# One TensorE loop written out in part, the sigmoid table loaded elsewhere, and new orders around chunks 0 and 1 of the last stage

**Profile.** One profiled execution on the slowest core, in us unless ns is written; L12 is line 12 of the kernel. 1 busy time (PEld: TensorE's weight loads), 2 busy tenths in 40 slices (PEclk: granted clock), 3 DMA queues, 4 the chain that ended last, 5 costly groups with the idle time before them and its releaser, 6 DMA issues.

```text
span 357.2 us, 6808 instructions
## 1 busy us (share of the span) xinstructions
PE 340.5 (95%) x2568; PEld 306.5 (86%) x2568; DVE 231.5 (65%) x508; ACT 176.5 (49%) x300; POOL 73.1 (20%) x65
## 2 busy tenths in 40 slices
PE   6999999769999999999999999999999699999997
PEld 6887888659989989899899898998988587999986
DVE  6778899894482854836719357285380599988910
ACT  2333555422363835636547357173550889757322
POOL 3623899872000000000000000000400670000000
PEclk9999999998999999999999999999999999999999
DMA  7999999557048385493773946936311540101112
GB/s 200 424 412 407 412 412 359 183 165 263 16 181 287 122 274 195 178 353 119 272 251 118 334 140 240 336 124 234 117 33 44 139 125 22 59 31 59 60 53 97
DMA packets 31146, 70.11 MB, mean 196 GB/s; under 512 B 2704, under 2 KB 3216, under 8 KB 30608
## 3 DMA queue, kind: packets, MB, share of 16 engines
q1 hardware_dynamic: 26192, 59.25, 45.8%
q0 software_dynamic: 1920, 6.29, 5.4%
q10 hardware_dynamic: 3008, 4.22, 3.2%
HBM read 55.08 MB, written 14.68 MB: 195 GB/s over the span
## 4 chain that ended last, share of the span: by engine, by line
PE 81%; DMA 7%; DVE 5%; ACT 3%; issue 2%; POOL 1%; ACTq 0%; SPq 0%; POOLq 0%
PE bank L1188 78%; DMA qkv_sb<-qkv 7%; PE bank L1337 2%; PE bank L1440 1%; ACT w_sp L724 1%; DVE scores_sb L870 1%; DVE bank L917 1%; DVE member_rank L915 1%; POOL k_scaled L482 1%; ACT gate L738 1%; ACT x_all L748 1%; DVE hold L914 0%; DVE slot_f L927 0%; DVE x_sp L942 0%; PE bank L1384 0%
## 5 line engine op out<-in xcount | busy, mean ns | idle before, releaser
L1188 PE MATMUL bank<-w_sp,h_sp 128*128 128x512 f32 (+1 forms) x480 | 107.3, 381 | 0.0
L1188 PEld LDWEIGHTS bank<-w_sp,h_sp 128*128 128x128 f32 x480 | 86.4, 188 | 16.8
L1188 PE MATMUL bank<-x_sp,w_sp 128*128 128x256 f32 x768 | 93.8, 283 | 0.1
L1188 PEld LDWEIGHTS bank<-x_sp,w_sp 128*128 128x128 f32 x768 | 93.2, 192 | 0.8 <-issue 0.3
L955 DVE TENSOR_TENSOR w_sp<-w_raw,w_sp 128x1024 fp32r<-128x1024 f32 x60 | 70.8, 1222 | 12.5 <-ACT w_sp L601 12.2
L601 ACT ACTIVATE w_sp<-w_raw 128x1024 fp32r<-128x1024 f32 x68 | 68.6, 1057 | 13.7 <-PE bank L1188 13.7
L1035 DVE SCALAR_TENSOR_TENSOR h_sp<-bank,h_sp 128x512 fp32r<-128x512 f32 x32 | 22.1, 690 | 62.9 <-ACT h_sp L641 61.9
L641 ACT ACTIVATE h_sp<-bank 128x512 fp32r<-128x512 f32 x32 | 19.1, 598 | 47.3 <-PE bank L1188 47.3
L544 POOL DMA_INDIRECT x_all<-y_slots,early_u x3 | 3.9, 1288 | 170.4 <-DMA y_slots<-y_out 169.8
L1188 PE MATMUL bank<-w_sp 128*128 128x384 f32 x192 | 35.4, 338 | 3.0 <-ACT w_sp L724 2.8
L1188 PEld LDWEIGHTS bank<-w_sp 128*128 128x128 f32 x192 | 33.4, 188 | 4.7 <-issue 3.4
(11 more groups left out here) (140 smaller groups left out, 384.8 us busy)
## 6 DMA issues: line engine op xcount, KB each, us to landing
w_raw<-w SPq DMA_DIRECT2D x32, 1024.0 KB, 5.4
qkv_sb<-qkv SPq DMA_DIRECT2D x22, 512.0 KB, 12.8
x_slots<-zeros SPq DMA_DIRECT2D x4, 1024.0 KB, 14.9
x_in<-x_slots SPq DMA_DIRECT2D x7, 512.0 KB, 6.7
y_slots<-y_out ACTq DMA_DIRECT2D x7, 512.0 KB, 5.3
out<-x_in SPq DMA_DIRECT2D x11, 256.0 KB, 2.0
w_raw<-w_val SPq DMA_DIRECT2D x1, 1024.0 KB, 5.2
w_raw<-w_out SPq DMA_DIRECT2D x1, 1024.0 KB, 6.8
```

What stands on the lines that cost most here:

```text
L1188: return nc.tensor.matmul(o, lhsT, rhs, start=start, stop=stop, skip_group_check=free)
```

**Timings so far.**

| what | value |
|---|---|
| time, median of 3 (lowest to highest) | 358.95 us (358.54 to 360.78) |
| profiled execution | 359.05 us |
| its span, first to last instruction | 357.2 us |
| TensorE busy | 340.5 us, 95% of the span |
| VectorE, ScalarE busy | 231.5 us (65%), 176.5 us (49%) |
| granted TensorE clock | 0.995 of full speed |
| last row tile of the last expert transposed into chunk 0 | from 276.2 us of the span |

**Computes.**

```python
# stage 2: every token b, s has one expert e and a probability p[e]
h = np.maximum(x[b, s] @ w1[e], 0.0)          # 512 -> 1024
out[b, s] = p[e] * (h @ w2[e])                # 1024 -> 512
# stage 3: on x = out, 2 x 768 rows of 512
xp = np.concatenate([np.zeros((B, K - 1, D)), x], axis=1)
for k in range(K):                            # K = 5
    gate_pre += conv_w[k][None, None, :] * xp[:, k:k + S, :]
gate = 1.0 / (1.0 + np.exp(-gate_pre))
val = x @ w_val
return gate * val @ w_out
```

**Change tried.** TensorE's loop over experts runs over 3 to 6; experts 1 and 2 are written out with the same instructions. The loops of the other engines are as before. The one-element sigmoid that makes ScalarE load its sigmoid table moves from behind the experts to the last expert, ahead of the copies of that expert's result. `scale_y(2)` and `scale_y(3)` are taken out of ScalarE's old places: chunk 2 is scaled by VectorE, chunk 3 by ScalarE behind `high_yT(2)`. On ScalarE `high_prod(0, 0..1)` and `keep_yT(1)` come before `sigmoid(0, 2..3)`, and chunk 1 is written out with its own order. On VectorE the last two taps of tiles 2 and 3 of chunk 0 come behind `gated(0, (0, 1))` and `low_yT(1)`, `low_prod(0, (2, 3))` comes before chunk 1's taps, and chunk 1 is written out: its last three taps of tiles 2 and 3 come behind `gated(1, (0, 1))`, and `low_yT(2)` behind `gated(1, (2, 3))`. On TensorE all three row tiles of `project(0)` come before `values(1, (2, 3))`; before, the third came behind it.

```diff
--- before.py
+++ after.py
@@ -34,6 +34,7 @@
 CHUNKS = TOKENS // SEQ
 HALO = TAPS - 1
 FIRST = 3
+PEELED = 3
 LAST_AT = (E - 1) * CAP
 Q = 32
 LATE = 2
@@ -672,6 +673,8 @@
                     unit(e + 1, 2, 0)
                     unit(e + 1, 2, 1)
                 if not more:
+                    act.wait_ge(consts_ok, 5)
+                    nc.scalar.activation(sigmoid_of_one[:, :], ones[:, 0:1], ACT.Sigmoid)
                     act.wait_ge(first.y_stored, 16 * e)
                     for n, (a, cols, y_bank) in enumerate(LAST_PARTS):
                         act.wait_ge(first.mm2, 2 * e + 1 + n)
@@ -771,8 +774,6 @@
                     act.wait_ge(out_ok, n + 1 + i)
                     nc.scalar.activation(out_sb[:, n % 2, cols], out_bank[:, 0:DM // 2], ACT.Copy).then_inc(out_kept, 1)
 
-            act.wait_ge(consts_ok, 5)
-            nc.scalar.activation(sigmoid_of_one[:, :], ones[:, 0:1], ACT.Sigmoid)
             with act.If(n_over > 0):
                 act.wait_ge(over_gathered, 16 * TILES)
                 act.wait_ge(again_yT, 1)
@@ -782,19 +783,32 @@
             sigmoid(0, 0)
             sigmoid(0, 1)
             high_yT(1)
-            sigmoid(0, 2)
-            sigmoid(0, 3)
-            scale_y(2)
             high_prod(0, 0)
             high_prod(0, 1)
             keep_yT(1, range(DT))
+            sigmoid(0, 2)
+            sigmoid(0, 3)
             high_prod(0, 2)
             high_prod(0, 3)
-            for k in range(1, CHUNKS):
+
+            high_yT(2)
+            scale_y(3)
+            keep_out(0, 0)
+            sigmoid(1, 0)
+            sigmoid(1, 1)
+            keep_out(0, 1)
+            high_prod(1, 0)
+            high_prod(1, 1)
+            keep_out(0, 2)
+            sigmoid(1, 2)
+            sigmoid(1, 3)
+            keep_yT(2, (0, 1))
+            high_prod(1, 2)
+            high_prod(1, 3)
+            keep_yT(2, (2, 3))
+            for k in range(2, CHUNKS):
                 if k + 1 < CHUNKS:
                     high_yT(k + 1)
-                if k + 2 < CHUNKS:
-                    scale_y(k + 2)
                 sigmoid(k, 0)
                 sigmoid(k, 1)
                 keep_out(k - 1, 0)
@@ -1103,6 +1117,14 @@
                     nc.vector.tensor_tensor(yT_sp[k % 2][:, 1, d, :], yT_bank(k, d)[:, 0:SEQ],
                                             yT_sp[k % 2][:, 0, d, :].bitcast(F32), ALU.subtract).then_inc(yT_lo, 1)
 
+            def scale_y(k):
+
+                for s in range(3):
+                    t = (3 * (k % 2) + s) * B + k // 2
+                    dve.wait_ge(y_in[t], 16)
+                    nc.vector.tensor_scalar(y_all[:, t, :], y_all[:, t, :], p_tok[:, t:t + 1], None,
+                                            ALU.mult).then_inc(y_scaled, 1)
+
             def halo(k):
 
                 if k:
@@ -1162,12 +1184,24 @@
             low_yT(0)
             halo(0)
             conv(0, (0, 1))
-            conv(0, (2, 3))
+            conv(0, (2, 3), (0, 1))
             gated(0, (0, 1))
             low_yT(1)
+            scale_y(2)
+            conv(0, (2, 3), (2, 3))
             gated(0, (2, 3))
             low_prod(0, (0, 1))
-            for k in range(1, CHUNKS):
+            low_prod(0, (2, 3))
+
+            halo(1)
+            conv(1, (0, 1))
+            conv(1, (2, 3), (0,))
+            gated(1, (0, 1))
+            conv(1, (2, 3), (1, 2, 3))
+            gated(1, (2, 3))
+            low_yT(2)
+            low_prod(1, (0, 1))
+            for k in range(2, CHUNKS):
                 halo(k)
                 conv(k, (0, 1), (0, 1))
                 low_prod(k - 1, (2, 3))
@@ -1410,7 +1444,9 @@
                     pe.wait_ge(hot_ok, s + 1)
                     last = nc.tensor.transpose(ps_hot[a][:, s * P:(s + 1) * P], hot[:, s, a * P:(a + 1) * P], ident[:, :])
                 last.then_inc(hotT_ok, 1)
-            with pe.Fori(1, E - 1) as e:
+            for e in range(1, PEELED):
+                expert(e, True, False)
+            with pe.Fori(PEELED, E - 1) as e:
                 expert(e, True, False)
             expert(E - 1, False, False)
             late_yT(1, range(DT))
@@ -1487,7 +1523,10 @@
                 values(k, (0, 1))
                 if k + 1 < CHUNKS:
                     transpose_y(k + 1)
-                if k + 1 < CHUNKS:
+                if k == 1:
+                    project(0, (0, 1, 2))
+                    values(1, (2, 3))
+                elif k + 1 < CHUNKS:
                     project(k - 1, (0, 1))
                     values(k, (2, 3))
                     project(k - 1, (2,))
```

**Estimate beforehand.** TensorE was taken to bound the kernel, so only its idle time behind the experts could be won. The terms 0.7 + 1.1 - 0.5 gave 1.3 us less, 357.6 us, with a range from 355.9 to 359.1 us.

**After the run.** New time over old: 0.9914, so faster.

| | kernel before | kernel after |
|---|---|---|
| median of 13 executions each | 358.95 us | 356.14 us |
| lowest to highest | 357.79 to 361.13 us | 355.30 to 357.52 us |
| span of the profiled execution | 357.2 us | 355.0 us |

The ratio is 0.9914, with a 95% interval from 0.9891 to 0.9937. The change saves 2.8 us, where 1.35 us were forecast. The means differ by 3.1 us (359.26 against 356.16).

The account below looks back on a forecast made before the run.

Parts of the forecast that it names:

- Writing out experts 1 and 2 should do nothing: TensorE's expert loop: the jump back shows no cost, experts starting 23.40 and 23.32 us apart, so no gain.
- 0.7 of at most 1.3 us: Gap before chunk 0's values, where TensorE idles 2.83 us: gain from moving ScalarE's 1.28 us table load out of it.
- the right sign: Before chunk 0's values: TensorE began at 281.80, all four high parts written, so its own branch may be part.
- 1.1 us won: Waits of 0.2 and 0.9 us at chunks 1 and 2, for VectorE's product and ScalarE's copies, closed by new order.
- 0.5 us of new waits: Before chunk 2's values: full VectorE also scales chunk 2, whose low parts come later, costing 0.5 us.
- 0.6 us net behind it: Behind the gap, chunks 0 to 2: 1.1 us from the new orders less 0.5 us of new waits.
- 3.9 us of idle time at full clock: TensorE's whole idle time behind the experts, 3.9 us; over 1% faster would need nearly all of it.
- the strongest way to the other side: VectorE delays chunk 2's low parts and chunk 1's products 2 to 3 us, branch wins nothing: 360.0 us.

**Why the prediction was wrong: the branch, not the table, held TensorE, and its place is what the written-out experts change.**

**The main cause.** Before the change, TensorE's branch over the overflow block, which stands between the last expert and chunk 0's values, took 3.79 us; after it, 0.45 us. What decides is where the branch and its target lie among the 16 KB blocks in which instructions arrive: before, the target's block had not been fetched, and writing out experts 1 and 2 shifts both, so that it has. The kernel after with some 160 instructions more in the block that is never entered, and all else alike, has a branch of 3.72 us and measures 358.61 us, ratio 0.9982 to the kernel before; with the loop whole again it is 3.71 us and 0.9981. That the place decides is shown by this; that the time goes into fetching a block is read from the instruction packet that arrives while TensorE stands still. Without this the rest of the change is worth nothing that can be measured.

**"Writing out experts 1 and 2 should do nothing."** This is the step that failed: a term put at nothing without which the rest measured nothing. The rows behind it were right: the experts follow each other 23.4 and 23.3 us apart before and after, and no cost of the loop's jump shows. But they speak of the loop alone. Code that is written out also shifts all code behind it, and the cost fell on a branch that lay 28 us behind the loop's end.

**The size of the gap.** The prediction counted 0.7 of at most 1.3 us for the gap that TensorE has ahead of chunk 0's values, the bound being the length of ScalarE's table load. It saw the right sign, that TensorE began when all four of ScalarE's high parts were written though it needed one, and it named TensorE's own branch as a possible reason, but only as one that would make the win smaller. The gap shrank by 2.49 us (5.37 to 2.88 us from the last copy of expert 7 to the first values). Of these, 1.23 us are high parts that begin earlier behind that copy (3.48 to 2.25 us), and 1.26 us are the time that TensorE starts sooner behind them (1.89 to 0.63 us). The first is the table load, the second the branch, which ended later. Table load and branch ran side by side, so neither change alone shortens the kernel measurably: with the table moved alone the branch still took 3.85 us and the kernel 359.54 us, against 359.21 for the kernel before beside it; with the experts written out alone TensorE waited 1.54 us for ScalarE, then 1.42 us for VectorE, and the kernel took 359.25 us. Both together, with the old orders, gave 356.56 us, ratio 0.9924.

**The clock.** The prediction had no term for it, because the profiled execution before shows full clock behind the experts. Three other profiles with the long standstill of TensorE ahead of chunk 0's values (2.75 to 2.92 us) show it fall behind that: the granted clock was 0.50 for 3.4 us, and 36 products took 7.9 to 8.1 us instead of 6.5: 1.5 us. Such a profile is one execution; the mean granted clock of every execution shows how often. One stretch of 3.4 us at half lowers it by about 0.005 (half of 3.4 us over 357). The profiles of all kernels have one or two such stretches earlier too (3.4 or 6.8 us in all, between 69 and 84 us), so a mean of 0.995 is one stretch, 0.990 two, and 0.986 or less at least three: more than the profiles show ahead of the branch.

| kernel | TensorE's branch | executions with mean clock 0.986 or less |
|---|---|---|
| before, beside the experiments | long | 28 of 48 |
| table moved alone | long | 5 of 10 |
| after, loop whole again | long | 9 of 10 |
| after, never-entered block longer | long | 5 of 10 |
| after | short | 0 of 13 |
| experts written out alone | short | 0 of 10 |
| table moved and experts written out, old orders | short | 0 of 8 |
| after, four experts written out | short, then 1.75 us | 4 of 10 |

With 28 of 48 executions at 1.5 us the mean of the kernel before carries about 0.9 us of this. With the 2.4 us that the last stage is shorter in the profiles (80.76 less 78.40) it makes 3.3 us, an estimate, against 3.1 us between the measured means. The times bear out the price: of the 48, the 28 average 360.2 us and the 16 at 0.995 average 358.0, 2.2 us for two stretches more, while one of the earlier stretches costs the kernel after 0.5 us (356.36 at 0.990 against 355.85 at 0.995). Where the clock fell is seen in the profiles alone; that it fell behind the branch in the other executions is inferred from the counts.

**The orders of chunks 0 and 1.** The forecast was 1.1 us won and 0.5 us of new waits. With table and experts changed but the orders as before, the stretch from chunk 0's values to `project(1)` took 36.47 us, with the new orders 35.32: 1.15 us won in the profile. In the times it is not resolved: 356.56 us, ratio 0.9924 (0.9894 to 0.9954), against 0.9914 for the whole change. Compared with the kernel before, whose stretch took 35.20 us, it did not shrink, because TensorE comes to it 2.5 us earlier and ScalarE's high parts only 1.2 us (2.25 us behind the last copy of expert 7 instead of 3.48): the new orders are what keeps the early start from being given back. The 0.5 us of new waits was forecast for chunk 2's values; there TensorE did not stop. It stopped 0.57 us for VectorE's product ahead of `project(0)` and 0.28 us for ScalarE ahead of a transposition, while VectorE was busy for 34.09 of 35.30 us.

**The sum.** Forecast were 0.7 us at the gap and 0.6 us net behind it. Measured in the profiles were 2.49 us won at the gap and 0.12 us lost behind it; the clock, some 0.9 us by the estimate above, had no term.

**What held.** The measured 356.14 us lie inside the stated range of 355.9 to 359.1 us, near its lower end, and the change stayed within 1% by its median (the interval reaches 0.9891). That is in part luck: the range rested on 3.9 us of idle time at full clock, and part of what was won is clock. What was named as the strongest way to the other side, VectorE late by 2 to 3 us, did not come.

**What to carry to other kernels.**

A branch over a block that is never entered may not be free: look up its duration on the sequencer, and where it takes microseconds, see whether an instruction packet arrives while it waits; its cost hangs on where the target lies, so any edit ahead of it or inside it can switch it on or off. When two waits of different engines end at nearly the same place, price a change by the later of them, and reckon with parts that bring nothing alone and more together. One profile may miss a clock drop that more than half of the executions pay: read the granted clock of every execution.

**What the runs showed of the hardware.**

TensorE's branch over the never-entered block took 3.71 to 3.85 us in four kernels and 0.35 to 0.45 us in four others. In the four slow cases an instruction packet of 16 KB started 1.05 to 1.15 us behind the branch's start and took 1.25 to 1.42 us, and the branch ended 1.3 to 1.4 us behind the packet. In the kernel before, no such packet came between one at 124.4 and one at 261.6 us, while the loop over experts ran. The Trainium skill, "Advanced Engine Details and Errata", section "Control Flow Timing", gives about 0.1 us for a compare-and-branch; the trace shows less for ScalarE (0.05 us) and far more here. After TensorE had stood still for 2.75 to 2.92 us behind the last expert, its granted clock was at half (1.2 GHz) for 3.4 us in three profiles and stayed full in that of the kernel before. At this place no profile shows it after a standstill of at most 1.54 us, except with four experts written out, where standstills of 0.33 and 1.75 us, two products apart, were followed by it. The length of the standstill alone does not settle it: earlier in the kernel, where TensorE works in short pieces, a standstill of 2.31 us was followed by half clock in the kernel after (from 70.0 us) and not in the kernel before.
